# First pair's rows on two DMA queues with semaphores by kind, and the MLP's last outputs copied bank by bank

## What was changed

The seven loads of the first pair are counted by three semaphores (K, Q, ends) instead of one. The two large loads of Q and the load of tau go out from ScalarE, ahead of its table load; the others stay on SyncE. TensorE waits for each kind where it transposes it. Later pairs keep their seven loads, their order and their single semaphore.

In the last step of the MLP's last group, the last matmul of each bank raises a semaphore, and the copies of that group wait for their own bank. TensorE then waits for all four banks before it raises the semaphore of the step.

```diff
@@ -152,6 +152,8 @@
         tau_set = sem("tau_set")
         live_set = sem("live_set")
         raw_in = [sem(f"raw_in{b}") for b in range(2)]
+
+        first_k, first_q, first_ends = sem("first_k"), sem("first_q"), sem("first_ends")
         v_in = [sem(f"v_in{b}") for b in range(2)]
         w_raw_in = sem("w_raw_in")
         w_split = sem("w_split")
@@ -195,6 +197,14 @@
         def probs_of(c, h):
             return probs[c][:, h * S:(h + 1) * S]
 
+        def load_main(eng, raw, src, i, h, done):
+            eng.dma_start(raw[i % 2][:, 0:LAST, h * D:(h + 1) * D],
+                          src[2 * i + h, 0:MAIN, :].rearrange("(p c) d -> p c d", c=LAST)).then_inc(done, 16)
+
+        def rows_in(eng, i):
+
+            eng.wait_ge(raw_in[i % 2], 112 * ((i + 1) // 2))
+
         block = ctx.enter_context(nc.Block())
 
         @block.sync
@@ -203,15 +213,17 @@
                 b = i % 2
                 if i >= 2:
                     sp.wait_ge(ends_set, i - 1)
-                for raw, src in ((k_raw, kf), (q_raw, qf)):
+                for h in range(2):
+                    load_main(sp, k_raw, kf, i, h, first_k if i == 0 else raw_in[b])
+                if i >= 1:
                     for h in range(2):
-                        sp.dma_start(raw[b][:, 0:LAST, h * D:(h + 1) * D],
-                                     src[2 * i + h, 0:MAIN, :].rearrange("(p c) d -> p c d", c=LAST)).then_inc(raw_in[b], 16)
+                        load_main(sp, q_raw, qf, i, h, raw_in[b])
+                ends_in = first_ends if i == 0 else raw_in[b]
                 sp.dma_start(k_raw[b][0:TAIL, LAST, :].rearrange("p (a d) -> p a d", a=2),
-                             kf[2 * i:2 * i + 2, MAIN:S, :].rearrange("a p d -> p a d")).then_inc(raw_in[b], 16)
+                             kf[2 * i:2 * i + 2, MAIN:S, :].rearrange("a p d -> p a d")).then_inc(ends_in, 16)
                 for h in range(2):
                     sp.dma_start(q_raw[b][h * TAIL:(h + 1) * TAIL, LAST, h * D:(h + 1) * D],
-                                 qf[2 * i + h, MAIN:S, :]).then_inc(raw_in[b], 16)
+                                 qf[2 * i + h, MAIN:S, :]).then_inc(ends_in, 16)
 
             def load_v(i):
                 b = i % 2
@@ -235,7 +247,6 @@
                 sp.dma_start(w_raw[:], w_in_v[:, i // 4, (i % 4) * WPART:(i % 4 + 1) * WPART]).then_inc(w_raw_in, 16)
 
             load_rows(0)
-            sp.dma_start(tau_col[:], tau.broadcast_to([P, 1])).then_inc(tau_in, 16)
             load_rows(1)
             load_w(0)
             load_v(0)
@@ -311,8 +322,10 @@
         def _(pe):
             def transposed_k(i):
                 b = i % 2
-                pe.wait_ge(raw_in[b], 112 * (i // 2 + 1))
-                if i >= 1:
+                if i == 0:
+                    pe.wait_ge(first_k, 32)
+                else:
+                    rows_in(pe, i)
                     pe.wait_ge(elo_done, 2 * i)
                 for c in range(LAST):
                     last = pe.transpose(qk_bank(i, "k")[:, c * P:(c + 1) * P], k_raw[b][:, c, :], ident[:])
@@ -324,6 +337,8 @@
                     pe.wait_ge(rbc_done, i - 1)
                 elif i == 1:
                     pe.wait_ge(klo_done, 2)
+                else:
+                    pe.wait_ge(first_q, 32)
                 for c in range(LAST):
                     last = pe.transpose(qk_bank(i, "q")[:, c * P:(c + 1) * P], q_raw[b][:, c, :], ident[:])
                 last.then_inc(q_set, 1)
@@ -332,6 +347,7 @@
                 b = i % 2
                 if i == 0:
                     pe.wait_ge(setup_done, 8)
+                    pe.wait_ge(first_ends, 48)
                 elif i == 1:
                     pe.wait_ge(qlo_done, 2)
                 else:
@@ -509,6 +525,9 @@
                     act.wait_ge(x_tail_done, i)
                 nc.scalar.activation(rinv_bc[:, MAIN:S], m_ps[:, TAIL:2 * TAIL], ACT.Copy).then_inc(rbc_tail_done, 1)
 
+            for h in range(2):
+                load_main(act, q_raw, qf, 0, h, first_q)
+            act.dma_start(tau_col[:], tau.broadcast_to([P, 1])).then_inc(tau_in, 16)
             nc.scalar.preload_act_table(ACT.Exp)
             k_hi(0)
             q_hi(0)
@@ -814,6 +833,7 @@
         g_hi_done = sem("g_hi_done")
         g_done = sem("g_done")
         y_step = sem("y_step")
+        last_bank = sem("last_bank")
         yt_act = sem("yt_act")
         yt_dve = sem("yt_dve")
         row_set = sem("row_set")
@@ -1169,6 +1189,13 @@
                     for m, (w, g) in enumerate(((hi, g_hi), (hi, g_lo), (lo, g_hi))):
                         last = pe.matmul(y_ps[d][:, 0:cols], w, g_of(g, q, f),
                                          start=(f == 0 and m == 0), stop=(f == FC - 1 and m == 2))
+                    if q == ENDQ and f == FC - 1:
+
+                        last.then_inc(last_bank, 1)
+                if q == ENDQ and f == FC - 1:
+                    pe.wait_ge(last_bank, KC)
+                    pe.sem_inc(y_step, 1)
+                    return
                 last.then_inc(y_step, 1)
 
             def early_ranks():
@@ -1343,12 +1370,15 @@
 
             def copy_y(q):
 
-                act.wait_ge(y_step, FC * (q + 1))
+                if q < ENDQ:
+                    act.wait_ge(y_step, FC * (q + 1))
                 if q == 0:
                     act.wait_ge(w_lo_done, FC)
                 else:
                     act.wait_ge(row_set, blocks(q)[0])
                 for d in range(2):
+                    if q == ENDQ:
+                        act.wait_ge(last_bank, d + 1)
                     nc.scalar.activation(y_T[:, d, 0:width(q)], y_ps[d][:, 0:width(q)], ACT.Copy).then_inc(yt_act, 1)
 
             def copy_row(m):
@@ -1497,10 +1527,13 @@
                                 piece_of(group_of(w_hi, j // 2), j).bitcast(F32), ALU.subtract).then_inc(star_lo, 1)
 
             def copy_y(q):
-                dve.wait_ge(y_step, FC * (q + 1))
+                if q < ENDQ:
+                    dve.wait_ge(y_step, FC * (q + 1))
                 if q >= 1:
                     dve.wait_ge(row_set, blocks(q)[0])
                 for d in range(2, KC):
+                    if q == ENDQ:
+                        dve.wait_ge(last_bank, d + 1)
                     V.tensor_copy(y_T[:, d, 0:width(q)], y_ps[d][:, 0:width(q)]).then_inc(yt_dve, 1)
 
             def sum_logits(m):
```

## The computation

```python
# attention: q, k, v are (4, 8, 576, 64)
scores = scale * np.matmul(q, k.transpose(0, 1, 3, 2))
thresh = np.max(scores, axis=-1, keepdims=True) - tau
scores = np.where(scores >= thresh, scores, -1000000000.0)
scores = scores - np.max(scores, axis=-1, keepdims=True)
attn = np.exp(scores)
attn = attn / (np.sum(attn, axis=-1, keepdims=True) + 1e-09)
x = np.matmul(attn, v)            # then laid out as (2304, 512)
# MLP: w_in (512, 2048), w_out (2048, 512)
r = np.maximum(x @ w_in, 0.0)
x = (r * r) @ w_out
# experts: w1 (8, 512, 1024), w2 (8, 1024, 512)
logits = x @ w_gate
e_idx = np.argmax(logits, axis=1)
...
for e in range(E):
    mask = e_idx == e
    h = np.maximum(x[mask] @ w1[e], 0.0)
    out[mask] = gate_w[mask, None] * eom[mask, e, None] * (h @ w2[e])
```

## Baseline

| | |
|---|---|
| median of 3 runs | 1017.07 us (1016.64 to 1017.64) |
| the profiled execution's own time | 1017.85 us |
| its span | 1016.1 us |
| TensorE matmul busy | 995.0 us (98%) |
| VectorE busy | 624.3 us (61%) |
| ScalarE busy | 586.9 us (58%) |
| GpSimd busy | 419.1 us (41%) |
| TensorE busy from 0 to 14 us | 7.30 us |
| TensorE busy from 300 to 314 us (end of attention) | 12.64 us |
| TensorE busy from 730 to 740 us (MLP to experts) | 9.55 us |
| DMA packets of the hardware queues | 81778, 24.0% of 16 engines |

### Its profile

The page is one execution under the profiler, slowest core; times in us unless marked ns, Lnnn a source line. Parts: engine busy times, 40 slices in busy tenths (PEclk is TensorE's granted clock), DMA queues, the critical chain, the costliest instruction groups (busy, mean ns, idle before and its releaser), DMA issues.

```text
span 1016.1 us, 19281 instructions
## 1 busy us (share of the span) xinstructions
PE 995.0 (98%) x6731; PEld 830.4 (82%) x6731; DVE 624.3 (61%) x1220; ACT 586.9 (58%) x922; POOL 419.1 (41%) x725
## 2 busy tenths in 40 slices
PE   7999999999998999999999999999999999999996
PEld 5888888888887888888888888889978888888884
DVE  5889888888885334222422332235787777777773
ACT  4788788787884233222322332233658888888883
POOL 4778778778783000000000000000008866666763
PEclk9999999999999999999999999999999999999999
DMA  4232222322213110020011001006399157351110
GB/s 116 56 86 71 70 71 72 86 69 58 64 30 95 52 42 1 21 46 18 1 42 42 0 21 42 22 2 169 120 327 401 48 197 289 111 198 41 34 41 34
DMA packets 85385, 84.04 MB, mean 83 GB/s; under 512 B 49711, under 2 KB 64559, under 8 KB 85298
## 3 DMA queue, kind: packets, MB, share of 16 engines
q1 hardware_dynamic: 81778, 72.41, 24.0%
q0 software_dynamic: 3520, 10.49, 3.0%
HBM read 69.24 MB, written 15.21 MB: 83 GB/s over the span
## 4 chain that ended last, share of the span: by engine, by line
PE 67%; DVE 1%; issue 0%; ACT 0%; POOL 0%; ACTq 0%; POOLq 0%; DVEq 0%
PE h_ps L1153 20%; PE y_ps L1170 19%; PE y_ps L1234 16%; PE row_ps L1234 8%; PE h_ps L1265 2%; PE row_ps L1139 2%; PE y_ps L1224 1%; PE h_ps L1139 0%; POOL out_dram L1061 0%; DVE y_row L1704 0%; DVE x_lo L1472 0%; PE row_ps L1214 0%; ACT x_hi L1323 0%; ACT h_sb L1379 0%; PE row_ps L1208 0%
## 5 line engine op out<-in xcount | busy, mean ns | idle before, releaser
L1486 DVE TENSOR_TENSOR g_buf<-r_buf 128x512 f32<-128x512 f32 (+1 forms) x80 | 51.1, 638 | 221.1 <-ACT r_buf L1338 220.4
L1338 ACT ACTIVATE r_buf<-h_ps 128x512 f32<-128x512 f32 (+1 forms) x80 | 44.4, 555 | 234.7 <-PE h_ps L1153 234.6
L954 POOL TENSOR_TENSOR w_lo<-w_experts,w_hi 128x2048 fp32r<-128x2048 f32 x20 | 126.1, 6307 | 74.0 <-ACT w_hi L1397 73.7
L1397 ACT ACTIVATE w_hi<-w_experts 128x2048 fp32r (+1 forms) x100 | 150.4, 1564 | 0.5 <-PE row_ps L1234 0.5
L1072 POOL MEMSET ones<- 128x128 bf16 x1 | 0.2, 210 | 357.6 <-DVE x_lo L1472 357.6
L954 DVE TENSOR_TENSOR w_lo<-w_experts,w_hi 128x1024 fp32r<-128x1024 f32 (+1 forms) x80 | 137.0, 1753 | 5.3 <-ACT w_hi L1397 5.0
L480 ACT ACTIVATE e_sb<-s_sb,stats,live 128x576 f32<-128x576 f32 x144 | 124.6, 866 | 21.6 <-POOL stats L265 20.0
L1153 PE MATMUL h_ps<-x_hi,w_in_hi 128*128 128x512 f32 (+1 forms) x320 | 120.4, 376 | 2.3 <-DVE x_lo L1472 2.3
L1153 PE MATMUL h_ps<-x_hi,w_in_lo 128*128 128x512 f32 (+1 forms) x320 | 118.6, 371 | 0.0
L1153 PE MATMUL h_ps<-x_lo,w_in_hi 128*128 128x512 f32 (+1 forms) x320 | 118.5, 370 | 0.0
L1170 PE MATMUL y_ps<-g_hi,w_out_hi 128*128 128x512 f32 (+1 forms) x320 | 117.9, 368 | 0.4 <-DVE g_lo L1491 0.4
(11 more groups left out here) (251 smaller groups left out, 2214.8 us busy)
## 6 DMA issues: line engine op xcount, KB each, us to landing
w_experts<-in_moe_w_dram SPq DMA_DIRECT2D x18, 2048.0 KB, 9.8
y_rows<-y_row SPq DMA_DIRECT2D x36, 128.0 KB, 2.4
k_raw<-in_k_dram SPq DMA_DIRECT2D x32, 128.0 KB, 3.1
q_raw<-in_q_dram SPq DMA_DIRECT2D x32, 128.0 KB, 3.0
w_raw<-in_moe_w_in_dram SPq DMA_DIRECT2D x16, 256.0 KB, 3.1
v_nat<-in_v_dram SPq DMA_DIRECT2D x16, 256.0 KB, 2.7
y_T<-in_moe_w_out_dram SPq DMA_DIRECT2D x16, 256.0 KB, 2.6
y_early<-y_row SPq DMA_DIRECT2D x32, 128.0 KB, 2.4
```

Source lines behind the costliest of these rows:

```text
L954: alu.tensor_tensor(group_of(w_lo, g)[:, c0:c1], raw_group(buf, g)[:, c0:c1], group_of(w_hi, g)[:, c0:c1].bitcast(F32), ALU.subtract).then ...
L1397: nc.scalar.activation(group_of(w_hi, g)[:, c0:c1], raw_group(buf, g)[:, c0:c1], ACT.Copy).then_inc(hi_done, 1)
```

## Forecast, written ahead of the run

The prediction took TensorE, busy 98% of the span, to bound the kernel. Gains of 2.2 us at the start and 0.35 us before the experts sum to 2.55 us of 1017.07 us: 1014.5 us, range 1013.6 to 1015.7 us.

## On the chip

The kernel needs nearly the same time, 0.16% less.

The changed kernel took 1015.91 us (median of 20 runs, 1014.70 to 1017.03), the kernel before 1017.57 us in 20 runs of the same comparison (1016.30 to 1018.92). The ratio is 0.9984, with a 95% interval of 0.9977 to 0.9990: 1.66 us less by the medians, 1.0 to 2.3 us by the interval. The direction was forecast; the size was not, and 1015.91 us lies above the forecast range.

A forecast was written before the change was run, and what follows sets the result against it.

The forecast's parts named there:

- All work behind moves forward with the start: Whole kernel: later work is released by events, not by a date, so it moves forward with any shortened TensorE wait.
- K lands at 4.6 to 4.9 us, worth 2.2 us: Kernel start: K's second load is in at 4.6 to 4.9 us, moving the chain to the first scores by about 2.2 us.
- The ends land ahead of their transposes: First pair: the small loads land at 5.5 us or a little later, before their transposes, 1.5 us behind K's first.
- The second pair's loads just suffice: Early attention: the second pair's loads move forward by three issues, 1.9 us, which just suffices.
- The copies give 0.35 us: Before the experts: with bank 0 copied earlier, TensorE resumes about 0.1 us behind the last MLP product, giving 0.35 us.
- The way to the other side: Start: extra and late second-pair loads stall work after first scores; with ScalarE's issues before its table load, 1017.6 us.

## Review

### Why the prediction was right in direction and too large in size

The main cause of the measured 1.66 us is the start. With one semaphore for all seven loads of the first pair TensorE began at 7.04 us; with K counted alone it began at 5.53 us, and the first scores moved by the same 1.51 us. With the loads changed and the copies left as before, the kernel took 1015.73 us against 1017.83 us (ratio 0.9981, 0.9971 to 0.9990); with the copies changed alone, 1017.51 us (ratio 0.9996, 0.9986 to 1.0005), which can't be told from no change. The semaphores alone don't bring the gain: with all loads and tau on SyncE, tau last, the kernel took 1017.16 us against 1017.83 us (ratio 0.9994, 0.9985 to 1.0004), because VectorE waited for tau until 8.47 us. With only tau on ScalarE's queue it took 1016.15 us against 1017.73 us (ratio 0.9984, 0.9974 to 0.9994).

- **All work behind moves forward with the start: right within the scatter.** The prediction said that what is gained at the first wait is kept. The 1.51 us at the start and 0.17 us between MLP and experts add up to 1.68 us, and the medians differ by 1.66 us. That the two agree so well is partly luck: with the same loads TensorE began at 5.53 to 5.91 us in four profiled executions, and the time from the first scores to the MLP varied from 304.17 to 305.03 us in seven of eight with the point at which TensorE's products became fast.
- **K lands at 4.6 to 4.9 us, worth 2.2 us: too large, and this is the step that failed.** The prediction took the 2.8 us to landing of the kernel before, where other loads follow behind K, and added 0.3 to 0.6 us for Q's loads beside it. In the changed kernel the second K load took 3.9 us from issue to landing, K's first packet started at 2.81 us instead of 2.30 us behind an issue at the same time, and the DMA engines were 90% busy from 2.0 to 4.5 us instead of 68%. TensorE began at 5.53 us, so the term of 2.2 us was 1.51 us. With Q's loads behind K on one queue and only tau on the other, TensorE began at 4.51 us with 65% busy: Q's 256 KB beside K cost about 1 us. Four kernels with Q beside K began at 5.53 to 5.91 us, two with Q behind K at 4.51 and 4.84 us. How much of the cost is the shared DMA engines and how much the issue from two engines at once, no run separates.
- **The ends land ahead of their transposes: right.** Their last issue ended at 4.40 us, and the transposes of the ends came 1.76 us behind K's first, with no wait on a DMA.
- **The second pair's loads just suffice: right.** Their first issue moved from 6.17 to 4.45 us, 1.7 us of the 1.9 us foreseen, and in the changed kernel TensorE did not wait for them. With Q's two issues back on SyncE it waited 0.96 us, until 11.54 us, which took the whole 0.55 us by which the first scores were ahead of the changed kernel. The last of these loads was issued by 10.14 us there and by 9.02 us in the changed kernel. So in the changed kernel they were in at about 10.4 us, an estimate, and TensorE used them at 11.07 us: a margin of some 0.6 us.
- **The copies give 0.35 us: half or less of it, the second term that missed.** The prediction had TensorE resume about 0.1 us behind its last product. The changed kernel has TensorE wait until its own last matmuls are complete, then raise a signal for others, then go on: 0.33 us idle. The transposes moved from 0.75 to 0.61 us behind the start of the last matmul (0.14 us), the first expert product from 3.11 to 2.94 us (0.17 us). With that wait put behind the transposes, they came 0.12 us and the expert product 2.58 us behind the start of that matmul.
- **The way to the other side, waits on later loads and ScalarE's issues ahead of its table load: it did not come.** The table load ended at 4.15 us, and ScalarE's first work came at 6.68 us.

The sum of the forecast was 2.55 us, the measured one 1.66 us; 0.7 us of the difference is K's landing and 0.2 us the copies. It was also drawn from a median of three runs (1017.07 us), while the kernel before took 1017.57 us in twenty; with that base the forecast would have been 1015.0 us, still 0.9 us too fast.

The profiled execution of the change was 1.08 us faster still, in stretches whose instructions are the same, and TensorE's speed is what differs there. Near the start, four 64x288 products took 0.68 us up to 18.66 us and 0.43 us from 22.54 us in the kernel before, in the changed one 0.68 us up to 17.14 us and 0.43 us from 20.15 us; that gave 0.53 us of attention. At the first MLP products the granted clock fell to 0.50 for a while in six of eight profiled executions, the kernel before among them, and stayed at 1.00 in two, the changed kernel's among them; its MLP was 0.55 us shorter. This doesn't need a change of the kernel, since executions of one kernel differ in the same way. Of the changed kernel's 20 executions, four had a mean granted clock of 0.998, like the two profiled ones without the slow stretch, and took 1014.98 us in the mean; the other sixteen had 0.994 to 0.997 and took 1016.12 us. With the loads changed alone it was four of ten, 1015.12 against 1016.25 us. That accounts for most of what its gain of 2.10 us has beyond the start: without those four it is 1.58 us ahead of the mean of the kernel before (1017.83 us, none of 25 at 0.998).

What is not settled is whether the change makes such executions more frequent. They were 4 of 20 in the changed kernel, but also 3 of 10 with the copies alone, whose start is that of the kernel before, and 1 in the 38 executions of the kernel before that were taken beside the experiments.

### What to carry to other kernels

Where one semaphore counts loads of several kinds, the first user waits for the last one: give what is needed first a semaphore of its own, and look at what else was hidden behind the old wait (here tau: with it last in the queue the first scores came at 10.42 us, with it on the other queue at 8.78 us). In this kernel a second queue saved issue time for what follows, but large loads issued beside the one that is needed first delayed it, by 0.7 to 1.4 us. And where an engine must signal the end of its own work to others, put that wait behind the next work that doesn't need it.

### What the runs showed of the hardware that was not expected

- ScalarE's DMA issues and its table load overlapped in one order only: with the table load written first it ran from 0.81 to 2.09 us, and the issues started at 0.85 us. With the issues written first the table load started at 2.87 us, when they were done.
- With ScalarE issuing two 128 KB loads at the same time, SyncE's queue started its first packet later: at 2.81 us instead of 2.30 us, behind an issue that started at 0.82 us in both. In none of the four kernels with Q beside K had a packet of SyncE's queue started by 2.7 us; in the kernel before 172 had. With only tau on ScalarE the first one started at 2.33 us.
- A SyncE issue of 128 KB took longer beside ScalarE's: two K issues 1.61 us instead of 1.37 us. With only tau's issue beside them it was 1.38 us.
- The first MLP products, behind an idle stretch of 2.3 us, ran for a while at a granted clock of 0.50 (1.2 GHz) in six of the eight profiled executions and at 1.00 (2.4 GHz) throughout in two, the full change's and that with TensorE's wait moved: from 316 to 318 us six 128x512 matmuls in the kernel before against eleven in the change. These two were also the shortest in the MLP from first to last matmul (413.61 and 413.84 us, the others 413.92 to 414.21 us). The Trainium skill, "TensorE: Matmul & The Clock Gate", Part 1, says that the number of slow matmuls varies between runs of one kernel. The executions here agree as far as their mean granted clock tells: 0.994 to 0.998 in the 20 of the changed kernel. With one profile of each kernel no run shows the number of slow matmuls directly.
- At the start a duration tells more than the clock column. The granted clock of the stretches up to 26 us reads 1.00 in all eight profiled executions, yet four 64x288 products took 0.68 or 0.69 us in the second scores and 0.42 to 0.44 us in the fifth. The first group at the fast level began between 15.9 and 22.8 us.
